# One chunk of 512 tokens, then one of 1024 with seven block products in place of eight in two layers

## The diff under test

Chunk 0 (512 tokens) keeps its four stages, and the attention of all eight later tiles is woven into it, one tile about every 12 steps, through stages 1 to 4. The other 1024 tokens go through the four layers together. Their layers 1 and 3 are made in pairs of output blocks: inputs and weights are cut into 2 x 2 blocks, and a pair is made of seven block products (Winograd's form of Strassen's method), each of 2 x 3 matmuls of 512 columns, in place of eight. Sums and differences of the input blocks are formed once for a layer (x_sum, y_sum), those of the weight blocks once for each pair (mix), and three results are copied out of PSUM and added to others there (copy_m1, copy_u2, copy_u4, c11, c22, c21). Layers 2 and 4 keep their number of matmuls for each token, over eight PSUM banks. The weights are loaded twice, not three times; in the wide part ScalarE rounds them and GpSimd does nothing. The hidden rows are kept unrounded in one buffer, with high parts in a small ring; buffers of attention are overlaid by those of the wide part.

```diff
-    BASES = ((7, 23, 39, 55), (3, 19, 35, 51), ())
-    K_AT = (29, 31, 32, 36)
...
+    WT = (NT - TILES) * P
+    HT = WT // 2
+    KH = KC // 2
+    PAIRS1, PAIRS = F1, F1 + F2 // 2
+    KEPT = 4
+    ENTRY, A_SLOT = (0, 8, 20, 28), 10
+    NARROW1, NARROW = 2 * F1 // KEPT, 2 * F1 // KEPT + F2 // 2
+    X11, X12, X_S4, X22, X_S1, X_S2, X_S3 = range(7)
+    M1, M2, M3, M4, M5, M6, M7 = range(1, 8)
...
+        def down_acc(o, half):
+
+            return Z[((6, 7), (0, 2), (3, 5), (1, 4))[o][half]]
...
+            def load_pair(q):
+
+                if q < 2:
+                    sp.wait_ge(w_lo_ready, SLOTS - 2 + 2 * q)
+                elif q == PAIRS1:
+                    sp.wait_ge(n_lo_ready, 4)
+                elif q == PAIRS1 + 1:
+                    sp.wait_ge(n_lo_ready, NARROW1)
+                else:
+                    sp.wait_ge(a_lo_ready, q - 1)
+                    sp.wait_ge(b_lo_ready, q - 1)
+                src = w_up[q] if q < PAIRS1 else w_up2[q - PAIRS1]
+                at = (q if q < PAIRS1 else q + 1) % 2
+                sp.dma_start(pair_raw(q)[:, 1:5, :, :].rearrange("p b k n -> p (b k) n"),
+                             src.rearrange("p (b n) -> p b n", n=P)).then_inc(pair_loaded[at], 16)
...
+            def pair_product(q, m):
+
+                wh, wl, blk, x, bank, opens = {
+                    M1: (a_at(w_hi, q), a_at(w_lo, q), 0, X11, 0, True), M2: (a_at(w_hi, q), a_at(w_lo, q), 1, X12, 2, True),
+                    M7: (a_at(w_hi, q), a_at(w_lo, q), 2, X_S3, 1, True), M5: (a_at(w_hi, q), a_at(w_lo, q), 3, X_S1, 0, False),
+                    M6: (a_at(w_hi, q), a_at(w_lo, q), 4, X_S2, 0, False),
+                    M4: (w_hi_b[:, q % 3], w_lo_b[:, q % 3], 0, X22, 1, False),
+                    M3: (w_hi_b[:, q % 3], w_lo_b[:, q % 3], 1, X_S4, 0, False)}[m]
+                for kk in range(KH):
+                    at = blk * KH + kk
+                    last = product(banks_of(q)[bank][:, :], wh[:, at, :], wl[:, at, :],
+                                   parts[:, x, 0, kk, :], parts[:, x, 1, kk, :], opens and kk == 0, kk == KH - 1, not opens)
+                return last
...
+            def m1(q):
+                pe.wait_ge(a_lo_ready, q + 1)
+                if q == 0:
+                    pe.wait_ge(xs_lo_ready, 7)
+                    pe.wait_ge(relu_ready, F2)
+                if q == 1:
+                    pe.wait_ge(rows_act, 2)
+                    pe.wait_ge(rows_dve, 2)
+                if q in (PAIRS1, PAIRS1 + 1):
+                    pe.wait_ge(y_lo_ready, 4)
+                else:
+                    c12_read(q - 2)
+                pair_product(q, M1).then_inc(m1_ready, 1)
+
+            def m2(q):
+                if q == PAIRS1:
+                    pe.wait_ge(y_lo_ready, 8)
+                elif q == PAIRS1 + 1:
+                    pe.wait_ge(y_lo_ready, 13)
+                else:
+                    after(pe, c11_done, q - 1)
+                pair_product(q, M2).then_inc(m2_ready, 1)
+
+            def m3(q):
+                pe.wait_ge(b_lo_ready, q + 1)
+                pe.wait_ge(u4_copied, q + 1)
+                if q == PAIRS1:
+                    pe.wait_ge(y_lo_ready, 12)
+                pair_product(q, M3).then_inc(c12_ready, 1)
+
+            def m4(q):
+                pe.wait_ge(c22_done, q + 1)
+                if q == PAIRS1:
+                    pe.wait_ge(y_lo_ready, 14)
+                pair_product(q, M4).then_inc(m4_ready, 1)
+
+            def m5(q):
+                pe.wait_ge(u2_copied, q + 1)
+                if q == PAIRS1:
+                    pe.wait_ge(y_lo_ready, 11)
+                pair_product(q, M5).then_inc(u4_ready, 1)
+
+            def m6(q):
+                pe.wait_ge(m1_copied, q + 1)
+                if q == PAIRS1:
+                    pe.wait_ge(y_lo_ready, 9)
+                pair_product(q, M6).then_inc(u2_ready, 1)
+
+            def m7(q):
+                if q not in (PAIRS1, PAIRS1 + 1):
+                    after(pe, c21_done, q - 1)
+                pair_product(q, M7).then_inc(m7_ready, 1)
+
+            def pair_cycle(q, carried):
+
+                m1(q)
+                m2(q)
+                if carried:
+                    m3(q - 1)
+                m6(q)
+                m7(q)
+                if carried:
+                    m4(q - 1)
+                m5(q)
+
+            def down_wide(k, kt, o, frees):
+
+                pe.wait_ge(n_lo_ready, k + 1)
+                pe.wait_ge(hw_lo_ready, kt + 1)
+                blk = 2 * (kt % KEPT) + o % 2
+                for half in range(2):
+                    cols = halves(half)
+                    last = product(down_acc(o, half)[:, :], n_hi_at(k)[:, blk, :], n_lo_at(k)[:, blk, :],
+                                   hw_hi(kt)[:, cols], hid_r[:, kt, cols], kt == 0, kt == F1 - 1)
+                    if kt == F1 - 1:
+                        last.then_inc(y_acc, 1)
+                if frees:
+                    last.then_inc(n_used, 1)
...
+            def pairs_of_values():
+                for q in range(PAIRS1):
+                    pair_cycle(q, q > 0)
+                last = PAIRS1 - 1
+                down_wide(0, 0, 0, False)
+                m3(last)
+                down_wide(0, 1, 0, False)
+                down_wide(0, 2, 0, False)
+                m4(last)
+                down_wide(0, 3, 0, False)
+
+            def down_rest():
+                pe.wait_ge(h1_ready, PAIRS1 - 1)
+                for kt in range(KEPT):
+                    down_wide(0, kt, 1, kt == KEPT - 1)
+                for k in (1, 2):
+                    for kt in range(KEPT * k, KEPT * (k + 1)):
+                        down_wide(k, kt, 0, False)
+                        down_wide(k, kt, 1, k == 1 and kt == 2 * KEPT - 1)
+                pe.wait_ge(h2_ready, PAIRS1)
+                for k in (0, 1):
+                    for kt in range(KEPT * k, KEPT * (k + 1)):
+                        down_wide(3 + k, kt, 2, False)
+                        down_wide(3 + k, kt, 3, kt % KEPT == KEPT - 1)
+                for o in (2, 3):
+                    for kt in range(2 * KEPT, F1):
+                        down_wide(5, kt, o, False)
+
+            def pairs_of_squares():
+                a, b = PAIRS1, PAIRS1 + 1
+                m1(a)
+                m7(a)
+                m1(b)
+                m7(b)
+                m2(a)
+                m6(a)
+                m2(b)
+                m5(a)
+                m6(b)
+                m3(a)
+                m5(b)
+                m4(a)
+                for q in range(PAIRS1 + 2, PAIRS):
+                    pair_cycle(q, True)
+                last = PAIRS - 1
+                for t in (0, 1):
+                    out_wide_tile(0, t)
+                m3(last)
+                for t in (0, 1):
+                    out_wide_tile(1, t)
+                for t in (0, 1):
+                    out_wide_tile(2, t)
+                m4(last)
+                for t in (0, 1):
+                    out_wide_tile(3, t)
...
+            def x_part_high(i, source, sums):
+
+                act.wait_ge(xn_ready, NT)
+                after(act, sums_x, sums)
+                act.activation(parts[:, i, 0, :, :], source, ACT.Copy, scale=-1.0 if i == X_S1 else 1.0).then_inc(xs_hi_ready, 1)
...
+            def copy_m1(q):
+                act.wait_ge(m1_ready, q + 1)
+                if q < PAIRS1:
+                    after(act, p1_ready, q - 1)
+                if q in (PAIRS1, PAIRS1 + 1):
+                    act.wait_ge(y_lo_ready, (6, 9)[q - PAIRS1])
+                after(act, gw_ready, g_count.get((2 * (q - PAIRS1 - 2), 0), 0))
...
+            def tanh1(q):
+                act.wait_ge(c11_done, q + 1)
+                if q < 2:
+                    act.wait_ge(stored[q], 16)
+                after(act, h1_ready, q - 1)
...
+            def mix(q):
+
+                at, nth = ((q if q < PAIRS1 else q + 1) % 2), (q // 2 if q < PAIRS1 else PAIRS1 // 2 + (q - PAIRS1) // 2)
+                dve.wait_ge(pair_loaded[at], 16 * (nth + 1))
+                raw = pair_raw(q)
+                dve.tensor_tensor(raw[:, 5:7, :, :].rearrange("p b k n -> p b (k n)"),
+                                  raw[:, 1:4:2, :, :].rearrange("p b k n -> p b (k n)"),
+                                  raw[:, 2, :, :].rearrange("p k n -> p (k n)").unsqueeze(1).to_broadcast([P, 2, KH * P]),
+                                  ALU.subtract).then_inc(mixed1, 1)
+                dve.wait_ge(mixed1, q + 1)
+                dve.tensor_tensor(raw[:, 7, :, :], raw[:, 3, :, :], raw[:, 5, :, :], ALU.add).then_inc(mixed2, 1)
+                dve.wait_ge(mixed2, q + 1)
+                dve.tensor_tensor(raw[:, 0, :, :], raw[:, 4, :, :], raw[:, 7, :, :], ALU.subtract).then_inc(mixed3, 1)
+
+            def a_low(q):
+                dve.wait_ge(a_hi_ready, q + 1)
+                dve.tensor_tensor(a_at(w_lo, q), pair_raw(q)[:, 3:8, :, :].rearrange("p b k n -> p (b k) n"),
```

(169 more changed lines are left out.)

1025 lines of the change are left out of this document (731 added, 294 removed).

## What the kernel has to compute

```python
def _moe_ref(x, w_gate, w_val, w_out, rms_g) -> np.ndarray:
    rms = np.sqrt(np.mean(x * x, axis=-1, keepdims=True) + 1e-06)
    xn = x / rms * rms_g
    g = xn @ w_gate
    silu = g * (1.0 / (1.0 + np.exp(-g)))
    val = xn @ w_val
    return (silu * val @ w_out).astype(np.float32)
...
def _moe2_ref(x, w_in, w_out, s, b) -> np.ndarray:
    h = x @ w_in
    r = np.maximum(h, 0.0)
    g = s * (r * r) + b
    return (g @ w_out).astype(np.float32)
...
    attn_out = _attn_ref(**attn_kwargs)
    B, H, S, D = attn_out.shape
    x = np.ascontiguousarray(attn_out.transpose(0, 2, 1, 3)).reshape(B * S, H * D)
    x = _moe_ref(x=x, **moe_kwargs)
    return _moe2_ref(x=x, **moe2_kwargs)
```

## Where the time went without the edit

| What | Value |
|---|---|
| median of three runs | 640.34 us (640.33 to 640.62) |
| span of the profiled execution | 638.2 us |
| PE busy | 633.4 us, 99%, 3345 matmuls |
| PE weight loads busy | 523.8 us, 82% |
| VectorE (DVE) busy | 377.2 us, 59% |
| ScalarE (ACT) busy | 204.0 us, 32% |
| GpSimd (POOL) busy | 185.2 us, 29% |
| granted TensorE clock | 9 tenths or more in all 40 slices |
| DMA | 70.70 MB, mean 111 GB/s |

### Profiler output for the unedited kernel

How to read it: one execution, slowest core, us unless ns; L and a number is a source line. 1 busy time by engine, 2 the same in 40 slices (tenths; PEclk the granted TensorE clock), 3 DMA queues, 4 the chain that set the end, 5 groups by cost and what they waited for, 6 DMA issues and landing times.

```text
span 638.2 us, 9009 instructions
## 1 busy us (share of the span) xinstructions
PE 633.4 (99%) x3345; PEld 523.8 (82%) x3345; DVE 377.2 (59%) x675; ACT 204.0 (32%) x507; POOL 185.2 (29%) x252
## 2 busy tenths in 40 slices
PE   9999999999999999999999999999999999999998
PEld 5799888888888888888888888888888888888886
DVE  8997786754777225657755577721466653477410
ACT  5854445242443004252633144300222210244100
POOL 6835153352211111432523421111211122211110
PEclk9999999999999999999999999999999999999999
DMA  9851622332233343222323323333432234233301
GB/s 319 288 182 41 237 77 84 90 120 100 99 100 101 131 129 121 102 87 67 96 75 100 101 97 100 119 112 99 133 99 83 75 107 132 66 101 97 100 1 66
DMA packets 30762, 70.70 MB, mean 111 GB/s; under 512 B 8192, under 2 KB 12416, under 8 KB 30720
## 3 DMA queue, kind: packets, MB, share of 16 engines
q1 hardware_dynamic: 29280, 67.52, 32.8%
q10 hardware_dynamic: 1440, 2.62, 1.1%
HBM read 66.98 MB, written 3.15 MB: 110 GB/s over the span
## 4 chain that ended last, share of the span: by engine, by line
PE 96%; DVE 2%; issue 1%; POOL 1%; ACT 0%; DVEq 0%; POOLq 0%
PE mlp L420 22%; PE mlp L421 22%; PE mlp L422 22%; PE scores L546 3%; PE scores L545 3%; PE scores L547 3%; PE attn_out L546 2%; PE turns L546 2%; PE turns L545 2%; PE attn_out L547 2%; PE attn_out L545 2%; PE turns L547 2%; PE turns L375 2%; PE scores L357 2%; PE mlp L393 1%; PE mlp L396 1%
## 5 line engine op out<-in xcount | busy, mean ns | idle before, releaser
L1177 POOL TENSOR_SCALAR w_hi<-w_raw 128x1024 fp32r<-128x1024 f32 x108 | 124.1, 1150 | 320.5 <-PE mlp L422 232.9
L420 PE MATMUL mlp<-x_hi,w_hi 128*128 128x512 f32 (+1 forms) x512 | 195.2, 381 | 0.0
L853 DVE TENSOR_TENSOR w_lo<-w_raw,w_hi 128x1024 fp32r<-128x1024 f32 x108 | 143.6, 1334 | 86.3 <-POOL w_hi L1177 86.3
L421 PE MATMUL mlp<-x_lo,w_hi 128*128 128x512 f32 (+1 forms) x512 | 192.7, 376 | 0.0
L422 PE MATMUL mlp<-x_hi,w_lo 128*128 128x512 f32 (+1 forms) x512 | 192.5, 376 | 0.0
L420 PEld LDWEIGHTS mlp<-x_hi,w_hi 128*128 128x128 f32 x512 | 96.3, 188 | 19.3 <-issue 1.5
L422 PEld LDWEIGHTS mlp<-x_hi,w_lo 128*128 128x128 f32 x512 | 96.3, 188 | 17.7
L421 PEld LDWEIGHTS mlp<-x_lo,w_hi 128*128 128x128 f32 x512 | 96.4, 188 | 16.8
L965 DVE SCALAR_TENSOR_TENSOR elem<-elem,s_col 128x512 f32<-128x512 f32 x48 | 43.4, 909 | 34.6 <-ACT elem L730 34.6
L1150 POOL TENSOR_SCALAR probs<-probs,row_inv 128x184 f32<-128x184 f32 x88 | 38.4, 453 | 83.8 <-DVE row_inv L894 83.8
L420 PE MATMUL mlp<-hid_hi,w_hi 128*128 128x512 f32 x144 | 57.3, 398 | 0.0
(11 more groups left out here) (143 smaller groups left out, 807.0 us busy)
## 6 DMA issues: line engine op xcount, KB each, us to landing
w_raw<-in_w_up SPq DMA_DIRECT2D x60, 512.0 KB, 3.5
w_raw<-in_w_down SPq DMA_DIRECT2D x24, 512.0 KB, 3.5
w_raw<-in_w_down SPq DMA_DIRECT2D x24, 384.0 KB, 2.9
qT<-in_q_t SPq DMA_DIRECT2D x11, 256.0 KB, 4.8
out<-elem ACTq DMA_DIRECT2D x10, 256.0 KB, 2.1
kT<-in_k_t SPq DMA_DIRECT2D x4, 464.0 KB, 4.7
kT<-in_k_t SPq DMA_DIRECT2D x4, 400.0 KB, 4.9
v_all<-in_v_win SPq DMA_DIRECT2D x6, 256.0 KB, 6.8
```

Source lines behind the costliest of these rows:

```text
L420: pe.matmul(acc, wh, hi, start=first, stop=False)
L421: pe.matmul(acc, wh, lo, start=False, stop=False)
L853: dve.tensor_tensor(w_lo[n % RING][:, :, :], w_raw[n % RING][:, :, :], w_hi[n % RING][:, :, :].bitcast(F32), ALU.subtract).then_inc(w_lo_r ...
L1177: pool.tensor_scalar(w_hi[n % RING][:, :, :], w_raw[n % RING][:, :, :], 1.0, 0.0, ALU.mult, ALU.add).then_inc(w_hi_ready, 1)
```

## On the chip

Change in run time: +1.8%.

The changed kernel takes 652.4 us (650.8 to 653.6, four runs) where the kernel before takes 640.4: 1.018 times as long, 95% interval 1.017 to 1.020. The forecast was 617 us.

A forecast was written before the change was run, and what follows sets the result against it. TensorE was taken to bound the kernel, its time being the number of matmuls times their distance. 640.3 - 26.9 for matmuls saved + 3.5 for the seams = 616.9, say 617 us, range 613 to 625.

The forecast's parts named there:

- The saving: Layers 1 and 3 of 1024 tokens: 840 matmuls of 512 columns in place of 960, removing 26.9 us.
- VectorE keeps up with the pairs: Pairs of layers 1 and 3: VectorE needs 8.6 us per pair, TensorE 9.4 us, so VectorE should keep up.
- The rival that each pair is held up by copies and adds: VectorE and ScalarE cost 1.5 us in each of 20 pairs, seams 3.5 us: 647 us; chance of slower 0.03.
- Attention moved into stage 3: Attention in stage 3, a tile per 12 steps: VectorE estimated busy eight tenths, called milder; no time added.
- One distance for all matmuls: Whole kernel: time is the number of matmuls times 0.2242 us, the distance taken from stage 1 without attention.
- The seams: Before the first pair and at layer 1's end 1 us each, at layer 3's start 1.5 us; 3.5 us added.

## Review

### Why the prediction was wrong

The prediction was 617 us; measured were 652.4, slower than before by 12 us. The main cause: PE stood idle 19.5 us in the first 512 tokens (chunk 0), waiting for the attention woven into their layers, and ran at half clock after some of these waits. Chunk 0 has four stages, one for each layer; a pair is two output blocks of the other 1024 tokens, made of seven products.

**The saving: right.** Counted were 960 - 840 = 120 matmuls of 512 columns and 26.9 us. Run with eight products for a pair the changed kernel takes 25.2 us more, and in the repaired version (below) 24.3 us more; with the eighth product two waits at the start of layer 3, 1.9 and 2.3 us, are gone, which is most of what is missing to 120 matmuls. VectorE keeps up with the pairs, as forecast: in a stretch of 57 us of them PE is busy 57.0 and VectorE 45.0. The rival that each pair is held up by copies and adds is refuted.

**Attention moved into stage 3: the step that failed.** The prediction called it milder because VectorE would be busy eight tenths, and put no wait of PE into its sum. The load was no problem (42.3 of 78 us); in stage 1, where VectorE was busy 67.7 of 88 us (32 to 120 us), PE did not wait at all. What counted was how long one tile's chain (mask, exponential, inverse, normalisation, transpose) takes through four queues that work in order, when every link stands behind a piece of the layer's work that itself waits for PE or for the weight split. In stage 3 a tile's first mask started 5.1 us after its last scores, and PE stood idle 15.9 us for the probabilities (14.4 of them in stage 3) and 3.6 us for the last tile's sum of squares. After some of these gaps PE ran at 1.2 GHz in place of 2.4 for a while: the mean granted clock was 0.987, 8.5 us, of which 1.6 fall into the idle time itself (of the 17.1 us at half clock PE was idle 3.3). Together about 26 us: this is the main cause. It is shown by undoing it: with masks, exponentials and normalisation pulled forward in their queues and put ahead of the ReLU and the square, and the last tile's values a step earlier, the kernel took 635.6 us, 16.8 less, at the same work. With the operands placed as below as well, it took 626.8 us, and with the spread of the norm two steps later 621.1 us, at full clock throughout (the repaired version). One place in a queue was not enough: with attention put ahead of the ReLU and the square in stage 3 alone the kernel took 649.6 us.

That VectorE and ScalarE hold strictly to the order of their queues is in the Trainium skill, "TensorE: Matmul & The Clock Gate", section "Architectural detail: the array is 16× 32×32, not 1× 128×128". The trace agrees: VectorE idled 3.78 us at a square while the scores for the mask behind it were there.

**GpSimd, named by the waits: the smaller part.** With its normalisation cut from 184 columns to 8 the kernel took 647.9 us, 4.5 us less, and 9.5 of the 15.9 us of waits stayed. Moving only the consumers later did not help: 661.6 us with the transposes two steps later, as the wait went to the next thing behind GpSimd's queue (18.3 us), and 653.4 us with transposes and norm about three steps later.

**One distance for all matmuls: the second step that failed.** The prediction multiplied by 0.2242 us throughout, a count of matmuls in a window that takes in those reaching over its edges; by start times it is 0.2267 us before. In the changed kernel it is about 0.2333 us in the pairs and in stages 1 and 3, as the inputs of these layers had come to lie elsewhere in SBUF. With 416 unused bytes ahead of them it was 0.2267 us again and the kernel took 646.0 us, 6.4 less; on top of the repaired attention the same bytes gave 8.8 us (635.6 to 626.8).

**The seams: put too high by 1.6 us.** Forecast were 3.5 us: 1 us before the first pair, 1 us at the end of layer 1, 1.5 us at the start of layer 3. The last cost 1.9 us in two waits for a copy; the other two cost no wait.

The account, between the spans of the two profiled executions: 638.2 - 120 x 0.2267 = 611.0; + 19.5 of waits in chunk 0, + 6.9 of clock, + 1.9 at layer 3 is 639.3; the placement, 1320 matmuls x 0.0067 us in chunk 0 and the pairs, counts 8.8: 648.1 of 651.8. 3.7 us stay open. The repaired version has a span of 618.7 us, 7.7 above the 611.0; 6.3 of them are waits of PE (7.6 us in all, where the kernel before has 1.3), 1.4 us stay open.

### What to carry to other kernels

Before work is woven into another stage, follow one item's chain through every queue in which it will stand and ask, at each link, what is ahead of it and what that waits for; busy shares say nothing of this (PE lost nothing where VectorE was 77% busy, and 14.4 us where it was 54% busy). If a consumer waits, shorten the chain first: a consumer moved later only hands the wait to the next one (661.6 us), while after shortening two steps of slack gave 5.7 us. And when tensors are moved in SBUF, compare the distance of matmul starts before and after: here a gap of 32 bytes was worth 14.4 us.

### What the runs showed of the hardware

- Where the operands of an fp32r matmul begin modulo 256 bytes sets its pace. In the kernel before, moving the inputs and hidden rows by 32, 64, 128, 256 and 512 bytes, with the weights left at 128, gave 655.0, 650.2, 654.0, 640.7 and 640.7 us, where none is 640.5 us; three matmuls take 0.70 us with 32 and 0.68 us with 256 or 512. Both sides count: stage 4, whose moving operand stayed and whose stationary one moved, slowed as well. It is not the distance of the two alone: in products whose two operands begin at the same place, three matmuls took 0.680 us with both at 128, but 0.693 with both at 224 and 0.691 with both at 0. What the rule is, and why, is open; no run moved the weights alone. The Trainium skill, "SBUF — State Buffer", section "Operand start alignment", asks of an fp32 operand only a multiple of 4 bytes and says that its runs timed nothing.
- The clock fell from 2.4 to 1.2 GHz after some gaps of PE and not after others. In the changed kernel it did after gaps of 1.3, 3.3 and 3.6 us (granted clock 0.91 from 120 to 140 us, 0.83 from 240 to 260 us), but not after four of 1.8 to 2.0 us between 200 and 240 us (1.00). With the chain pulled forward and attention first in stage 3, two equal gaps of 2.9 us came 26 us apart: after one the clock stayed full (1.00 from 190 to 205 us), after the other it fell (0.89 from 215 to 230 us). In all, 19.5 us of waits in chunk 0 came with 8.5 us of clock.
